# Block-sparse attention, routed experts and a feed-forward layer on one core: turning the experts' rows on VectorE in 32x32 blocks instead of on TensorE

## The chip, the core and the metric

One core of a Trainium2 chip runs the whole program in one launch. The metric is the device time of that launch in microseconds (us), here the median of three runs. The core has five engines that run their own instruction streams and wait for one another through semaphores: TensorE (PE in the profile; PEld is its loading of weights, PEq and PEldq its sequencer), VectorE (DVE), ScalarE (ACT), GpSimd (POOL) and SyncE (SP). A name with a q is the instruction queue of that engine, where DMA issues stand. On a matmul row, "p<-a,b" has the accumulation bank on the left, and then the two operands.

## The reference

Three layers follow each other. A token's attention output feeds a layer of eight experts, of which each token takes two, and their weighted sum feeds a dense layer.

```python
x = attention(q, k, v)                    # 2 x 768 tokens, 8 heads of 64 -> x: 1536 x 512
# experts: N = 1536 tokens, D = 512, E = 8, F = 1024, noisy gate, top 2
for e in range(E):
    for k in range(2):
        mask = top2[:, k] == e
        h = np.maximum(x[mask] @ w1[e], 0.0)
        out[mask] += top2_w[mask, k, None] * (h @ w2[e])
# dense: 512 -> 2048 -> 512
h = out @ w_in
return np.maximum(0.01 * h, h) @ w_out
```

All data are fp32. Each of the large products is computed as three matmuls of a high and a low part (hi x hi, lo x hi, hi x lo) of its operands, so each operand needs a high part (a rounding copy) and a low part (the difference).

## The kernel before

After the attention the 1536 x 2 pairs of token and expert are sorted by expert into tiles of 128 rows; there is room for 31 tiles (TILES), and this program goes through all of them. A tile t goes through these stages:

- **Its rows.** The first three tiles (FIRST = 3) come straight into x_first. For every later one GpSimd gathers 128 token rows by an indirect DMA into one of 7 slots of x_ring. SP stores the slot to DRAM (`store_tile`, L413) and loads it back into one of two halves of x_row (`load_row`, L408). The order of SP's queue is written out by hand: stores of tiles 3 to 9, loads of tiles 3 and 4, stores of tiles 10 to 23, and then the loads of tiles 5 and on. Each of these later loads first waits until the tile that used the same half has been turned (x_turned).
- **The turn of x.** A product needs the features on the partitions. TensorE turns the row tile with four 128x128 transposes against an identity (`turn_x`, L1422) into the bank xT_bank. ScalarE copies the bank to xT_hi (L798), VectorE subtracts to get xT_lo (`xT_out`, L1076).
- **First product.** 24 matmuls of 128x512 (L1435) of xT with the expert's w1. ScalarE applies the relu (h_row, L796), TensorE turns h with eight transposes (`turn_h`, L1427), ScalarE makes hT_hi (L801), VectorE hT_lo (`hT_out`, L1076).
- **Second product.** 24 more matmuls (L1435 too) of hT with w2. VectorE copies the result to y_row (`y_out`, L1082), and ScalarE's queue stores it.

The stages of three tiles are interleaved. For tile t TensorE first reads four entries of a table in memory (L1464, L1465: which expert's weights, and in which of two buffers, for tile t-2 and tile t), and then does the turn of x of tile t, the second product of tile t-2 (`second_of`, which waits for w2_ready, hT_lo_ready and y_ready), the turn of h of tile t-1, and the first product of tile t (which waits for xT_lo_ready). Its loop has 14 iterations of two tiles. VectorE's loop has one tile per iteration:

```python
with dve.Fori(3, TILES) as t:
    xT_out(t)
    y_out(t - 2)
    hT_out(t - 1)
```

GpSimd loads the experts' weights (stage, 512 KB each, fp32), and splits each into w_hi (L563) and w_lo (L565). `weight_piece` says which rows of w1 belong to which of the four chunks of 128 features.

Of the kernel before, what the change touches and what calls it, by code (L numbers as in the profile page):

```python
# [25 lines left out]
P = 128  # L26
# [22 lines left out]
N, DM, E, F = B * S, H * D, 8, 1024  # L49
NT = N // P  # L50
TPB = S // P
KD, KF = DM // P, F // P
TILES = (2 * N + E * (P - 1)) // P
# [4 lines left out]
FIRST = 3  # L58
FULL = 2 * N // P
RING = 7  # L60
ROWS = 2
GM = TPB * 2 * E
GT_COLS = TPB * 32
LOGITS_AT = 18
# [10 lines left out]
def build(nc, q, k, v, w_gate, w_noise, noise, w1, w2, w_in, w_out, out):  # L75
    ctx = ExitStack()
    with ctx:
# [8 lines left out]
        xs_dram = nc.dram_tensor("x_by_tile", (TILES * P, DM), F32).ap()  # L86
# [9 lines left out]
        ident = sb("ident", [P, P])  # L96
# [74 lines left out]
        with ExitStack() as room:  # L171
            x_ring = sb("x_ring", [P, RING, DM], where=room)
            x_row = sb("x_row", [P, ROWS, DM], where=room)
            x_first = sb("x_first", [P, FIRST, DM], where=room)
# [85 lines left out]
        h_bank, hT_bank, xT_bank, y_bank = p01, p23, p45[:, 0:DM], p67[:, 0:DM]  # L260
# [17 lines left out]
        def weight_piece(e, c):  # L278

            if c < KD:  # L280
                return w1[e, c * P:(c + 1) * P, :] if isinstance(e, int) else \
                    w1[bass.ds(e, 1), c * P:(c + 1) * P, :].rearrange("a p f -> p (a f)")
            r = (c - KD) * 2 * P
            if isinstance(e, int):
                return w2[e, r:r + 2 * P, :].rearrange("(a p) n -> p a n", p=P)
            return w2[bass.ds(e, 1), r:r + 2 * P, :].rearrange("o (a p) n -> p (o a) n", p=P)
# [20 lines left out]
        def is_later(count, least):  # L307

            return not isinstance(count, int) or count >= least
# [22 lines left out]
        def _(sp):  # L332
# [71 lines left out]
            def load_row(t):  # L404

                sp.wait_ge(xs_stored[(t - FIRST) % RING], 16 * ((t - FIRST) // RING + 1))
                half = (t - FIRST) % ROWS
                sp.dma_start(x_row[:, half, :], xs_dram[t * P:(t + 1) * P, :]).then_inc(x_row_loaded[half], 16)  # L408

            def store_tile(t):  # L410
                r, uses = (t - FIRST) % RING, (t - FIRST) // RING + 1
# [454 lines left out]
        def _(dve):  # L866
# [86 lines left out]
            for n in range(PAIRS):  # L953
                for g in range(GROUPS):
                    c = GROUPS * n + g
# [122 lines left out]
            def y_out(t, first=False, bank=y_bank):  # L1078
                dve.wait_ge(tiles_done, t + 2)
                if not first:  # L1080
                    dve.wait_ge(y_stored, 16 * t)
                nc.vector.tensor_copy(y_row[:], bank).then_inc(y_ready, 1)  # L1082

            def hT_out(t):
                dve.wait_ge(hT_hi_ready, t + 1)
                lo_part(hT_lo, hT_bank[:], hT_hi).then_inc(hT_lo_ready, 1)

            def xT_out(t):
                dve.wait_ge(xT_hi_ready, t + 1)
                lo_part(xT_lo, xT_bank, xT_hi).then_inc(xT_lo_ready, 1)  # L1090

            xT_out(0)
            xT_out(1)
            hT_out(0)
            xT_out(2)
            y_out(0, True)
            hT_out(1)
            with dve.Fori(3, TILES) as t:
                xT_out(t)
                y_out(t - 2)  # L1100
                hT_out(t - 1)
            dve.wait_ge(hT_hi_ready, TILES)
            lo_part(last_hT_lo, hT_bank[:], last_hT_hi).then_inc(hT_lo_ready, 1)
            y_out(TILES - 2)
# [77 lines left out]
        def _(pe):  # L1182
# [152 lines left out]
            for n in range(PAIRS):  # L1335
                c = GROUPS * n
# [74 lines left out]
            keep_warm(22, p01[:, BANK:BANK + P])  # L1411


            def turn_x(t, half=0, uses=0):
                if is_later(t, FIRST):
                    pe.wait_ge(x_row_loaded[half], 16 * uses)
                    rows = x_row[:, half, :]
                else:
                    pe.wait_ge(first_loaded[t], 16)
                    rows = x_first[:, t, :]  # L1420
                for c in range(KD):
                    last = nc.tensor.transpose(xT_bank[:, c * P:(c + 1) * P], rows[:, c * P:(c + 1) * P], ident[:])  # L1422
                last.then_inc(x_turned, 1)

            def turn_h():
# [52 lines left out]
                    between()  # L1478
                    second_product(w, range(KF // 2, KF)).then_inc(tiles_done, 1)

            def tile(t, age, half=0, uses=0):

                older = weights_of(t - 2) if age >= 2 else None
                loads, w = weights_of(t)
                if age == 0:
                    pe.wait_ge(second_lo, len(SECOND))
                turn_x(t, half, uses)
                if age == 0:
                    keep_warm(8, p01[:, BANK:BANK + P])
                if age >= 2:  # L1490
                    second_of(t - 2, older, age == 2)
                if age >= 1:
                    pe.wait_ge(h_ready, t)
                    turn_h().then_inc(h_turned, 1)
                pe.wait_ge(w1_ready, loads)
                if age == 0:
                    pe.wait_ge(xT_hi_ready, 1)
                    first_tile_product(w).then_inc(h_done, 1)
                else:
                    pe.wait_ge(xT_lo_ready, t + 1)  # L1500
                    first_product(w).then_inc(h_done, 1)

            pe.wait_ge(table_done, 1)
            for t in range(3):
                tile(t, t)
            assert FIRST == 3 and (TILES - FIRST) % ROWS == 0
            with pe.Fori(0, (TILES - FIRST) // ROWS) as j:
                for half in range(ROWS):
                    tile(ROWS * j + FIRST + half, 3, half, j + 1)
            def turn_last():  # L1510
                pe.wait_ge(h_ready, TILES)
                turn_h().then_inc(h_turned, 1)
# [95 lines left out]
```

## Time and profile before

| what | us |
|---|---|
| three runs | 779.66, 778.45, 776.06 |
| median of them | 778.45 |
| span of the profiled execution, first to last instruction | 774.9 |
| TensorE busy in that span | 752.8 |
| GpSimd busy | 368.9 |
| VectorE busy | 262.4 |
| ScalarE busy | 230.2 |

The profile is of a further execution, of which the span is known and no device time apart from it; the median of the three runs lies 3.55 us above that span. The granted TensorE clock is 1.000 over the whole span, so a duration in one stage can be held against one in another. The expert stage runs from about 116 us to 490 us.

### The profile page before, as it was taken

How to read it: one execution, taken by the hardware profiler on the slowest of the kernel's cores; microseconds unless marked ns; L12 is line 12 of the kernel's file. 1: busy time of each engine (PE TensorE's matmuls, PEld its weight loads, DVE VectorE, ACT ScalarE, POOL GpSimd, SP SyncE). 2: the span in 40 equal slices, each digit the busy share in tenths (PEclk: the TensorE clock that was granted, in tenths of full speed). 3: DMA queues.
4: the chain of work that ended last, by engine and by line, in shares of the span. 5: the costliest groups of instructions: out<-in, count | busy, mean ns of one | idle time of the engine just before them, and what ended most of it. 6: DMA issues, size and time to landing. Idle time of an engine off the chain costs nothing.

```text
span 774.9 us, 13108 instructions
## 1 busy us (share of the span) xinstructions
PE 752.8 (97%) x4507; PEld 617.3 (80%) x4508; DVE 262.4 (34%) x457; ACT 230.2 (30%) x384; POOL 368.9 (48%) x313
## 2 busy tenths in 40 slices
PE   7789899999999999999999999999999999999998
PEld 6666757878888888888888888888888888888886
DVE  2878671212121222212222121255343334332223
ACT  4677762121212222121221212144222222221221
POOL 6279827469787787879388843710100000000000
PEclk9999999999999999999999999999999999999999
DMA  9899646993544526262554512271111001010001
GB/s 177 182 224 236 230 169 190 320 343 125 189 136 114 214 79 217 95 203 95 176 165 171 182 51 73 77 247 38 41 43 45 37 11 44 0 55 0 0 1 54
DMA packets 77041, 97.74 MB, mean 126 GB/s; under 512 B 45768, under 2 KB 49008, under 8 KB 76976
## 3 DMA queue, kind: packets, MB, share of 16 engines
q1 hardware_dynamic: 58832, 45.52, 21.1%
q0 software_dynamic: 12464, 43.79, 17.5%
q10 hardware_dynamic: 5712, 7.99, 2.8%
q8 instruction: 21, 0.34, 0.2%
q14 instruction: 12, 0.10, 0.0%
HBM read 75.43 MB, written 23.59 MB: 128 GB/s over the span
## 4 chain that ended last, share of the span: by engine, by line
PE 90%; DVE 4%; ACT 2%; DMA 2%; issue 1%; ACTq 1%; POOL 0%; SPq 0%; DVEq 0%; POOLq 0%
PE p L1435 43%; PE p L1540 6%; PE p L1542 6%; PE p L1541 6%; PE p L1555 6%; PE p L1557 5%; PE p L1556 5%; PE p L1427 3%; PE p L1422 2%; DMA v_win<-in_v 2%; ACT scores L668 1%; PE p L1243 1%; DVE scores L881 1%; PE p L1264 1%; PE p L1212 1%
## 5 line engine op out<-in xcount | busy, mean ns | idle before, releaser
L565 POOL TENSOR_TENSOR w_lo<-stage,w_hi 128x1024 fp32r<-128x1024 f32 x56 | 134.1, 2395 | 4.7
L1435 PE MATMUL p<-w_hi,hT_hi 128*128 x240 | 96.5, 402 | 0.0
L1435 PE MATMUL p<-w_hi,xT_hi 128*128 x240 | 96.0, 400 | 0.3 <-DVE xT_lo L1076 0.3
L654 POOL DMA_INDIRECT y_pick<-y_by_tile,slots x20 | 19.2, 959 | 157.4 <-PE p L1527 132.4
L1435 PE MATMUL p<-w_lo,hT_hi 128*128 x240 | 93.9, 391 | 0.0
L1435 PE MATMUL p<-w_lo,xT_hi 128*128 x240 | 93.6, 390 | 0.0
L1435 PE MATMUL p<-w_hi,xT_lo 128*128 x240 | 93.5, 390 | 0.0
L1435 PE MATMUL p<-w_hi,hT_lo 128*128 x240 | 93.5, 390 | 0.0
L1540 PE MATMUL p<-f_xT_hi,w_hi 128*128 (+2 forms) x200 | 77.2, 386 | 0.8 <-DVE f_xT_lo L1120 0.8
L801 ACT CAST hT_hi<-p 128x1024 fp32r<-128x1024 f32 x30 | 30.5, 1016 | 155.5 <-PE p L1427 155.5
L1541 PE MATMUL p<-f_xT_lo,w_hi 128*128 (+2 forms) x200 | 76.2, 381 | 0.0
L1542 PE MATMUL p<-f_xT_hi,w_lo 128*128 (+2 forms) x200 | 76.2, 381 | 0.0
L1555 PE MATMUL p<-w_hi,f_hT_hi 128*128 128x512 f32 x192 | 74.8, 390 | 0.1
L1556 PE MATMUL p<-w_lo,f_hT_hi 128*128 128x512 f32 x192 | 74.7, 389 | 0.0
L1557 PE MATMUL p<-w_hi,f_hT_lo 128*128 128x512 f32 x192 | 74.7, 389 | 0.0
L1128 DVE SCALAR_TENSOR_TENSOR f_h<-p,f_h 128x512 f32<-128x512 f32 x48 | 33.1, 690 | 119.9 <-ACT f_h L831 119.9
L1076 DVE TENSOR_TENSOR xT_lo<-p,xT_hi 128x512 fp32r<-128x512 f32 x31 | 21.4, 691 | 147.9 <-ACT xT_hi L798 147.9
L796 ACT ACTIVATE h_row<-p 128x1024 f32<-128x1024 f32 x30 | 30.8, 1027 | 135.5 <-PE p L1435 129.5
L831 ACT COPY f_h<-p 128x512 f32<-128x512 f32 x48 | 28.2, 588 | 143.2 <-PE p L1542 143.2
L563 POOL TENSOR_SCALAR w_hi<-stage 128x1024 fp32r<-128x1024 f32 x56 | 59.1, 1056 | 16.9 <-DMA stage<-in_moe_w 14.2
L1082 DVE COPY y_row<-p 128x512 f32<-128x512 f32 x31 | 21.5, 693 | 116.5 <-PE p L1435 116.5
L1435 PEld LDWEIGHTS p<-w_lo,hT_hi 128*128 128x128 f32 x240 | 45.0, 188 | 9.9
(231 smaller groups left out, 1281.8 us busy)
## 6 DMA issues: line engine op xcount, KB each, us to landing
stage<-in_moe_w POOLq DMA_DIRECT2D x48, 512.0 KB, 4.5
w_land<-in_moe_w SPq DMA_DIRECT2D x16, 512.0 KB, 5.2
y_by_tile<-y_row ACTq DMA_DIRECT2D x29, 256.0 KB, 2.3
x_by_tile<-x_ring SPq DMA_DIRECT2D x28, 256.0 KB, 5.5
x_row<-x_by_tile SPq DMA_DIRECT2D x28, 256.0 KB, 3.5
v_win<-in_v SPq DMA_DIRECT2D x8, 384.0 KB, 5.9
x_tokens<-x_out SPq DMA_DIRECT2D x12, 256.0 KB, 5.6
out<-f_y SPq DMA_DIRECT2D x9, 256.0 KB, 2.0
```

What stands on the lines that cost most here:

```text
L563: pool.tensor_scalar(w_hi[:, par, cols], stage[:, c % STAGES, :], 1.0, 1.0, ALU.mult, ALU.mult).then_inc(hi_split, 1)
L565: pool.tensor_tensor(w_lo[:, par, cols], stage[:, c % STAGES, :], w_hi[:, par, cols].bitcast(F32), ALU.subtract).then_inc(lo_split, 1)
L796: nc.scalar.activation(h_row[:], h_bank[:], ACT.Relu).then_inc(h_ready, 1)
L801: nc.scalar.copy(hT_hi[:].rearrange("p c m -> p (c m)"), hT_bank[:]).then_inc(hT_hi_ready, 1)
L1128: nc.vector.scalar_tensor_tensor(out=h, in0=f_h_bank[c % 2], scalar=0.01, in1=h, op0=ALU.mult, op1=ALU.max).then_inc(f_leaky_done, 1)
L1435: last = nc.tensor.matmul(bank, a, w, start=(c == 0 and i == 0), stop=(c == left_hi.shape[1] - 1 and i == 2))
L1540: nc.tensor.matmul(to, hi, f_xT_hi[:, cols], start=(k == 0), stop=False)
L1541: nc.tensor.matmul(to, hi, f_xT_lo[:, cols], start=False, stop=False)
L1542: last = nc.tensor.matmul(to, lo, f_xT_hi[:, cols], start=False, stop=(k == KD - 1))
L1555: nc.tensor.matmul(f_y_bank[m], f_hT_hi[:, c % 2, rows], hi, start=(c == 0), stop=False)
L1556: nc.tensor.matmul(f_y_bank[m], f_hT_hi[:, c % 2, rows], lo, start=False, stop=False)
L1557: last = nc.tensor.matmul(f_y_bank[m], f_hT_lo[:, c % 2, rows], hi, start=False, stop=(c == FC - 1))
```

## The change

From the fourth tile on, x is no longer turned by TensorE. SP loads a row tile in four DMAs, one for each quarter of 128 features, so that quarter j of the features lies on the partitions 32j to 32j+31, and the four groups of 32 rows follow each other along the free axis. A single VectorE transpose then turns every 32x32 block in its place, into xT_bank. The features come out in another order: partition p of chunk c holds feature 4p + c. So the rows of w1 are loaded in that order too, and the three first tiles, which TensorE still turns, are read with a stride of four features. VectorE's transpose for tile t+1 stands behind `xT_out(t)` and ahead of `y_out(t-2)` and `hT_out(t-1)`. TensorE's loop becomes one tile per iteration, VectorE's two.

```diff
-                return w1[e, c * P:(c + 1) * P, :] if isinstance(e, int) else \
-                    w1[bass.ds(e, 1), c * P:(c + 1) * P, :].rearrange("a p f -> p (a f)")
+                return w1[e].rearrange("(p c) f -> p c f", c=KD)[:, c, :] if isinstance(e, int) else \
+                    w1[bass.ds(e, 1)].rearrange("a (p c) f -> p c (a f)", c=KD)[:, c, :]
...
-                sp.dma_start(x_row[:, half, :], xs_dram[t * P:(t + 1) * P, :]).then_inc(x_row_loaded[half], 16)
+                for j in range(QUADS):
+                    of = xs_dram[t * P:(t + 1) * P, j * P:(j + 1) * P].rearrange("(a r) d -> r a d", r=QUAD)
+                    sp.dma_start(x_row[j * QUAD:(j + 1) * QUAD, half, :].rearrange("r (a d) -> r a d", a=QUADS), of).then_inc(x_row_loaded[half], 16)
...
+            def turn_row(t, half, uses):
+
+                dve.wait_ge(x_row_loaded[half], 16 * QUADS * uses)
+                dve.wait_ge(xT_lo_ready, t)
+                nc.vector.transpose(xT_bank.rearrange("p (c a t) -> p c a t", c=KD, a=QUADS),
+                                    x_row[:, half, :].rearrange("p (a d c) -> p c a d", a=QUADS, c=KD)).then_inc(x_turned, 1)
+
             xT_out(0)
             xT_out(1)
             hT_out(0)
             xT_out(2)
+            turn_row(FIRST, 0, 1)
             y_out(0, True)
             hT_out(1)
-            with dve.Fori(3, TILES) as t:
+
+            def tile(t, half, uses):
+
                 xT_out(t)
+                if half is not None:
+                    turn_row(t + 1, half, uses)
                 y_out(t - 2)
                 hT_out(t - 1)
+
+            assert (TILES - FIRST) % ROWS == 0
+            with dve.Fori(0, (TILES - FIRST) // ROWS - 1) as j:
+                tile(ROWS * j + FIRST, 1, j + 1)
+                tile(ROWS * j + FIRST + 1, 0, j + 2)
+            tile(TILES - 2, 1, (TILES - FIRST) // ROWS)
+            tile(TILES - 1, None, 0)
...
-            def turn_x(t, half=0, uses=0):
-                if is_later(t, FIRST):
-                    pe.wait_ge(x_row_loaded[half], 16 * uses)
-                    rows = x_row[:, half, :]
-                else:
-                    pe.wait_ge(first_loaded[t], 16)
-                    rows = x_first[:, t, :]
+            def turn_x(t):
+                pe.wait_ge(first_loaded[t], 16)
                 for c in range(KD):
-                    last = nc.tensor.transpose(xT_bank[:, c * P:(c + 1) * P], rows[:, c * P:(c + 1) * P], ident[:])
+                    last = nc.tensor.transpose(xT_bank[:, c * P:(c + 1) * P], x_first[:, t, c:DM:KD], ident[:])
...
-                turn_x(t, half, uses)
+                if not is_later(t, FIRST):
+                    turn_x(t)
...
-            with pe.Fori(0, (TILES - FIRST) // ROWS) as j:
-                for half in range(ROWS):
-                    tile(ROWS * j + FIRST + half, 3, half, j + 1)
+            with pe.Fori(FIRST, TILES) as t:
+                tile(t, 3)
```

First VectorE's stream, at the entry of its loop over expert tiles; the first fence is the kernel before, whose loop body is one tile.

```order
L1098 UNCONDITIONAL_BRANCH
L1098 ISA
L1076 TENSOR_TENSOR xT_lo<-p,xT_hi 128x512 [waits xT_hi_ready]
L1081 ISA [waits tiles_done]
L1082 COPY y_row<-p 128x512 [waits y_stored]
L1076 TENSOR_TENSOR hT_lo<-p,hT_hi 128x1024 [waits hT_hi_ready]
L1098 REGISTER_ALU
L1098 COMPARE_AND_BRANCH
```

The same place of the changed kernel, from the last tile ahead of the loop to the first half of the loop's body.

```order
L1081 TENSOR_TENSOR xT_lo<-p,xT_hi 128x512 [waits xT_hi_ready]
L1101 STREAM_TRANSPOSE p<-x_row 128x512 [waits xT_lo_ready,x_row_loaded0]
L1087 COPY y_row<-p 128x512 [waits tiles_done]
L1081 TENSOR_TENSOR hT_lo<-p,hT_hi 128x1024 [waits hT_hi_ready]
L1121 UNCONDITIONAL_BRANCH
L1121 ISA
L1081 TENSOR_TENSOR xT_lo<-p,xT_hi 128x512 [waits xT_hi_ready]
L1099 ISA
L1101 STREAM_TRANSPOSE p<-x_row 128x512 [waits xT_lo_ready,x_row_loaded1]
L1084 REGISTER_ALU
L1086 ISA [waits tiles_done]
L1087 COPY y_row<-p 128x512 [waits y_stored]
```

The transpose is new on VectorE, and the copy to y_row and the subtraction to hT_lo now stand behind its wait for the row (x_row_loaded).

Next TensorE's stream at the start of a tile in its loop, between the table reads and the second product, in the kernel before.

```order
L1465 TENSOR_LOAD table
L1465 ISA x2
L1416 ISA
L1422 MATMUL p<-ident,x_row 128x128 [waits x_row_loaded0]
L1422 MATMUL p<-ident,x_row 128x128 x3
L1471 REGISTER_ALU [waits w2_ready]
L1435 ISA [waits y_ready,hT_lo_ready]
L1435 MATMUL p<-w_hi,hT_hi 128x512
```

The same place in the changed kernel.

```order
L1484 TENSOR_LOAD table
L1484 ISA x2
L1490 REGISTER_ALU [waits w2_ready]
L1454 ISA [waits y_ready,hT_lo_ready]
L1454 MATMUL p<-w_hi,hT_hi 128x512
L1454 MATMUL p<-w_hi,hT_lo 128x512
```

The four transposes and the wait for the row are gone, and the second product's wait follows the table reads directly.

Last SP's queue, where the first loads of rows stand between the stores, in the kernel before (gathered and xs_stored have one semaphore for each slot of x_ring).

```order
L413 DMA x_by_tile<-x_ring 128x512 [waits gathered6]
L408 DMA x_row<-x_by_tile 128x512 [waits xs_stored0]
L408 DMA x_row<-x_by_tile 128x512 [waits xs_stored1]
L413 DMA x_by_tile<-x_ring 128x512 [waits gathered0]
L413 DMA x_by_tile<-x_ring 128x512 [waits gathered1]
```

The same place in the changed kernel.

```order
L418 DMA x_by_tile<-x_ring 128x512 [waits gathered6]
L413 DMA x_row<-x_by_tile 32x4x128 [waits xs_stored0]
L413 DMA x_row<-x_by_tile 32x4x128 x3
L413 DMA x_row<-x_by_tile 32x4x128 [waits xs_stored1]
L413 DMA x_row<-x_by_tile 32x4x128 x3
L418 DMA x_by_tile<-x_ring 128x512 [waits gathered0]
```

The order is the same, and each load of a row is four DMAs instead of one.

## Rows read from the trace of the kernel before

**Rows 1.** The page's first part: busy us, share of the span, instructions.

```profile
PE 752.8 (97%) x4507; PEld 617.3 (80%) x4508; DVE 262.4 (34%) x457; ACT 230.2 (30%) x384; POOL 368.9 (48%) x313
```

**Rows 2.** The chain of waits, 140 to 186 and 476 to 492: start, us, what.

```profile
146.14 0.65 PE p L1422 x4
...
159.49 0.65 PE p L1422 x4
...
171.97 0.44 PE p L1422 x4
172.40 5.49 PE p L1435 x24
177.90 0.87 PE p L1427 x8
178.77 5.46 PE p L1435 x24
...
478.70 0.44 PE p L1422 x4
```

**Rows 3.** VectorE's timeline of one tile: start, us, instruction, [idle before, releaser].

```profile
173.54 0.69 DVE L1076 TENSOR_TENSOR xT_lo<-p,xT_hi 128x512 fp32r<-128x512 f32 x1 [4.72 <-ACT xT_hi L798]
178.03 0.69 DVE L1082 COPY y_row<-p 128x512 f32<-128x512 f32 x1 [3.80 <-PE p L1435]
179.86 1.23 DVE L1076 TENSOR_TENSOR hT_lo<-p,hT_hi 128x1024 fp32r<-128x1024 f32 x1 [1.14 <-ACT hT_hi L801]
```

**Rows 4.** Timeline of SP's queue, 100 to 165 us: start, us, issues.

```profile
122.22 15.60 SPq L413 DMA_DIRECT2D x_by_tile<-x_ring  x7
137.86 0.94 SPq L408 DMA_DIRECT2D x_row<-x_by_tile  x2
138.84 24.28 SPq L413 DMA_DIRECT2D x_by_tile<-x_ring  x14
163.25 0.91 SPq L408 DMA_DIRECT2D x_row<-x_by_tile  x2
```

**Rows 5.** The tile x_row: loads at 137.9 and 163.2, then all 28.

```profile
L408 SPq DMA_DIRECT2D x_row<-x_by_tile x1: 453/453/453, 137.9 to 137.9; - x1
...
DMA to landing us min/median/max: 7.4/7.4/7.4
...
L408 SPq DMA_DIRECT2D x_row<-x_by_tile x1: 381/381/381, 163.2 to 163.2; - x1
...
DMA to landing us min/median/max: 8.0/8.0/8.0
...
L408 SPq DMA_DIRECT2D x_row<-x_by_tile x28: 319/320/453, 137.9 to 454.6; - x28
...
DMA to landing us min/median/max: 2.5/3.5/8.7
```

**Rows 6.** DMA queues (packets, MB, share), 160 to 168 us, then 169 to 177.

```profile
q0 software_dynamic: 611, 2.20, 68.0%
q1 hardware_dynamic: 578, 1.06, 34.5%
...
q0 software_dynamic: 293, 1.07, 38.6%
```

**Rows 7.** Tile table's reads (ns min/median/max), and TensorE's weight-load waits, 180 to 480 us.

```profile
L1464 PEldq TENSOR_LOAD <-table x62: 297/308/1734, 116.0 to 488.5; - x62
L1465 PEldq TENSOR_LOAD <-table x62: 294/300/1005, 116.8 to 489.1; - x62
...
PEld p L1422 <- issue: 1.0, 4, 0.3
```

**Rows 8.** Groups of instructions by line and form: busy us, mean ns, idle before.

```profile
L1422 PE MATMUL p<-ident,x_first 128*128 128x128 f32 x12 | 1.8, 274 | 0.0
```

**Rows 9.** Waits of GpSimd, 180 to 500 us: us in total, times, longest.

```profile
POOL stage L518 <- PE p L1435: 12.8, 3, 11.1
POOL w_hi L563 <- DMA stage<-in_moe_w: 9.3, 4, 4.7
```

More of the change, by code:

```diff
@@ L61 @@
 ROWS = 2
+QUAD = 32
+QUADS = P // QUAD
+assert QUADS == KD
 GM = TPB * 2 * E
@@ L1479, in second_of, with tile @@
                     second_product(w, range(KF // 2, KF)).then_inc(tiles_done, 1)
-            def tile(t, age, half=0, uses=0):
+            def tile(t, age):
                 older = weights_of(t - 2) if age >= 2 else None
@@ L1505, in _ @@
                 tile(t, t)
-            assert FIRST == 3 and (TILES - FIRST) % ROWS == 0
-            with pe.Fori(0, (TILES - FIRST) // ROWS) as j:
-                for half in range(ROWS):
-                    tile(ROWS * j + FIRST + half, 3, half, j + 1)
+            assert FIRST == 3
+            with pe.Fori(FIRST, TILES) as t:
+                tile(t, 3)
             def turn_last():
```

## The prediction

> **What bounds the kernel now.** I read the page first: TensorE is busy 97% of the span [rows 1]. Then the chain of waits, in the stretch that the change touches. From 172 us on every expert tile is one chain on TensorE, with nothing between the pieces: turn of x 0.44 us (L1422), second product of an older tile 5.49, turn of h 0.87, first product 5.46 [rows 2]. That is 12.26 us per tile, and the last turn of x at 478.70 confirms it: (478.70 - 171.97) / 25 = 12.27. So whatever is taken off TensorE there comes off the end. Then I looked at who could fail to keep up: VectorE's timeline of one tile [rows 3], SP's queue and the landing of the rows of x at the start of the expert stage [rows 4, 5], the DMA queues there [rows 6], and TensorE's sequencer [rows 7].
>
> **The change part by part.**
>
> *Removed from TensorE.* 28 turns of x. From tile 6 to tile 30, 25 of them at 0.44 us each: **-11.0 us**. Those of tiles 3, 4 and 5 (0.65, 0.65 and 0.44 on the chain [rows 2]) I don't count one by one, since what sets the start of tile 5's second product is another thing, below.
>
> *Added to VectorE.* One block turn of 128x512 per tile. No row shows such an instruction. The nearest row is VectorE's copy of 128x512 from a PSUM bank to y_row, 0.69 us [rows 3]; it is the lower end. Above, four times that, 2.8 us, for the 16-byte steps in which the turn reads. I take 0.69. In steady state VectorE ends xT_lo at 173.54 + 0.69 = 174.23 and idles 3.80 us until y_row [rows 3], so either end is hidden: y_row and hT_lo (0.69 and 1.23) could still follow a turn of 174.23 + X and be done before the next second product at 172.40 + 11.82 = 184.22, as long as X is under about 8.0 us.
>
> *Moved: who waits for a row of x.* Before, TensorE alone waited for the row, just ahead of its turn. Now VectorE waits, one tile earlier, and y_row and hT_lo of the older tiles stand behind the waiting instruction. TensorE's next second product waits for both (y_ready, hT_lo_ready). From a row's landing to that product it is now turn 0.69 + y_row 0.69 + hT_lo 1.23 + some 0.3 for four hand-overs (y_row starts 0.13 after the product that it waits for ended, 177.90 to 178.03 [rows 2, 3]; an estimate) = 2.9 us.
> For most rows this costs nothing: a load is issued when the turn two tiles back is done, some 24 us ahead, and lands in 3.5 us at the median [rows 5]. Two places are different, because there SP's queue is late.
> Tile 3: its row's load is issued at 137.86, behind seven stores, and lands 7.4 us later, at 145.3 [rows 4, 5]; TensorE turned it at 146.14 [rows 2]. With 2.9 us behind the landing the second product starts at 148.2 or later, not at 146.79. This delay is swallowed by the next one.
> Tile 5: its load is issued at 163.25, behind 14 stores, and lands 8.0 us later, at 171.25: just ahead of the turn at 171.97. Now 2.9 us follow the landing. So even with an unchanged landing the second product starts at 174.15 instead of 172.40: +1.75. Upper end: each row is four issues instead of one. Rows 3 and 4 put 6 more issues of about 0.45 us in front of the stores (2.7), row 5 has 3 more of 0.38 (1.1), and the longest landing of a row is 8.7 instead of 8.0 (0.7): landing at 175.75, product at 178.65: +6.25. The issues are partly covered, as the DMA queue behind them is the slower thing; I take the middle, landing 173.4, product at 176.3: **+3.9 us**. The loads of rows 6 and on come with a tile's slack behind it.
>
> *Exposed on TensorE's sequencer.* Ahead of each tile the sequencer reads four table entries, 0.3 us each at the median and up to 1.7 [rows 7], while the array works off its queue. Now every tile is a loop end (before, every second one), and the four turns no longer give the array 0.44 us of work that needs no registers between those reads and the second product. Before, four tiles from 180 us on show the weight load late by 0.25 us, at no visible cost of a whole step [rows 7]. Lower end 0; upper end 0.25 us at all 25 tiles, 6.25. Most reads are at the median, where the slack held: I take 0.05 per tile, **+1.3 us**.
>
> *The rest, at 0.* The permuted rows of the first weights move the same bytes in the same 4 KB rows. GpSimd does wait for such loads, 9.3 us in 4 times, but it also waits 12.8 us for TensorE to free the weights, and TensorE waits for no weights from 180 to 500 us [rows 9]; if that cover were gone, a later weight would show as a wait of L1454. The strided turns of tiles 0 to 2 are 12 of 274 ns [rows 8], in a pipeline (four take 0.44 us on the chain [rows 2], 0.11 each); twice as slow would be 1.3 us. VectorE's tail of two tiles outside its loop is code, not time.
>
> **Sum.** -11.0 + 3.9 + 1.3 = -5.8 us. The profiled execution's span is 774.9 us; the median of the runs shown lies 3.55 above it, which I take for what lies around the span and leave unchanged. So 769.1 us of span, 778.45 - 5.8 = 772.65, **772.7 us**. With all lower ends -9.25 (769.2), with all upper ends +1.5 (780.0).
>
> **Rivals.**
>
> *No wait at the start* (0.1). If the rows of tiles 3 and 5 land at the median of 3.5 us, all 28 turns come off: 28 x 0.44 = 12.3 us, 766.1 us. Against it: the queues run at this rate without a gap from 160 to 168 us [rows 6], and nothing in the change thins them.
>
> *The quarters crawl* (0.17). From 160 to 168 us the stores and row loads of SP (q1) and GpSimd's loads (q0) moved 578 and 611 packets, but 1.06 and 2.20 MB [rows 6]: equal counts, half the bytes. A row was 128 packets of 2 KB, and is now 512 of 512 bytes. At 578 / 8 = 72 packets per us a row takes 7.1 us instead of 1.8, 5.3 longer: landing at 178.7, product at 181.6, +9.2. Sum -11.0 + 9.2 + 1.3 = -0.5, 778.0 us. It holds only while q0 is full; from 169 to 177 us q0 moved 1.07 MB instead of 2.20 [rows 6], half of the time nothing, which is why I don't take it.
> The Trainium skill, DMA: Bandwidth & Descriptors, Queues, rings and completion order, says that an engine goes round its queues packet by packet; the equal counts in this trace agree, and by that rule small packets lose while another queue is full.
>
> *The sequencer is the bound* (0.12). Every tile 0.25 us late: -11.0 + 3.9 + 6.25 = -0.85, 777.6 us. For it: the late weight loads stand at loop ends alone; against it: they are 4 of 13.
>
> *Slower: the block turn is slow* (0.03). From X = 8.0 us on, VectorE paces the loop and each further us costs 26. It would end on the slow side (0.5%, 3.9 us) from about X = 8.4 us, 12 times the copy's row; at X = 9 it is about 799 us. VectorE's rows of 512 elements a partition all show 0.69 us [rows 3].
> The Trainium skill, VectorE: DVE Perf Modes, speaks against the change: Rules for kernel authors sends a 128x128 turn to TensorE where PSUM may take it, and The three transpose paths gives VectorE 311 ns for a 128x128 in 32x32 blocks (16-bit). By it four make 1.24 us, an estimate, and the sum would be -5.2 (0.55 more at tile 5); no run here shows it yet.
>
> **How the numbers follow.** The forecast has 0.58; 0.03 of slower is left for the second and third rival together (-11.0 + 9.2 + 6.25 = +4.5). The forecast's own range is 769.2 to 776. To hold 8 in 10 the range goes to 767.5 below (most of the first rival stays out) and 779 above, which takes in the second and third. A median of three moves by about 0.5%, 3.9 us; the runs before spread over 3.6. Faster than 774.6: most of the forecast (0.5), the first rival, some of the second and third: 0.65. Within 0.5%: 0.29. Slower: 0.06.
>
> **What would show it.** Right: no L1422 group for x_row, a tile period of 11.8 to 11.9 us, the block turn at 0.6 to 1.3 us on VectorE and no TensorE wait for it after 190 us; one wait of TensorE for hT_lo near 146 and one near 172 us, the second product of tile 5 at 174 to 179. Wrong in the sequencer step: idle "issue" time in front of the second product at each tile. Wrong in the packets: row loads landing after 178. Wrong altogether: a wait for hT_lo or y_row in every tile.

## The result, and the profile after

The changed kernel takes 772.33 us in the median of four runs (770.75 to 772.72), the kernel before 777.93 beside it: ratio 0.9915 [0.9897, 0.9933], 5.6 us less. A second set of runs gave 771.84 against 778.58, 0.9893 [0.9865, 0.9921]. The forecast was 772.7.

The page's first part of the changed kernel, to be held against [rows 1]: TensorE does 9 us less work, VectorE 30 us more.

```profile
PE 743.8 (96%) x4395; PEld 609.0 (79%) x4396; DVE 292.8 (38%) x485; ACT 230.1 (30%) x384; POOL 368.5 (48%) x313
```

The chain of waits of the changed kernel (start, us, what), from the first loaded row to tile 6. L1454 are the products (L1435 before), L1446 the turn of h (L1427).

```profile
142.07 6.36 DMA x_row<-x_by_tile
...
149.44 0.67 DVE y_row L1087
150.11 1.13 DVE hT_lo L1081
151.25 0.15 issue
151.40 7.12 PE p L1454 x24
158.52 0.87 PE p L1446 x8
159.39 5.46 PE p L1454 x24
164.84 1.01 issue
165.86 5.73 PE p L1454 x24
171.59 0.87 PE p L1446 x8
172.46 10.95 PE p L1454 x48
183.41 0.87 PE p L1446 x8
184.28 10.90 PE p L1454 x48
```

Three things are to be seen. The turn of x is gone, and a tile is now 10.90 + 0.87 = 11.77 us where it was 12.26 [rows 2]. At tile 3 the chain leaves TensorE altogether: it goes through the landing of the row, y_row and hT_lo. And the product behind that wait takes 7.12 us instead of 5.46.

What TensorE itself waited for between 140 and 490 us (us in total, times, longest):

```profile
PE p L1454 <- DVE hT_lo L1081: 3.3, 1, 3.3
PE p L1454 <- issue: 1.0, 1, 1.0
```

The table by stretch, around that wait (stretch, length, busy us of each engine, then the granted clock, DMA share, GB/s):

```profile
149.00:151.00 2.00, 0.00 (x0) 0.00 (x0) 2.00 (x3) 0.17 (x1) 0.53 (x1) 0.98 1.02 395
151.00:153.00 2.00, 1.60 (x4) 1.32 (x5) 0.87 (x2) 1.33 (x2) 1.39 (x3) 0.50 1.03 381
153.00:155.00 2.00, 2.00 (x8) 1.57 (x7) 1.17 (x2) 0.00 (x0) 1.70 (x2) 0.67 0.72 239
155.00:158.00 3.00, 3.00 (x15) 2.47 (x14) 0.00 (x0) 0.00 (x0) 2.09 (x4) 1.00 0.90 311
```

TensorE stood idle for 3.3 us, and when it began again the granted clock was 0.50, that is 1.2 instead of 2.4 GHz, up to some point between 153 and 155 us. A second product behind an idle time takes 5.73 us at a granted clock of 1.00 (at 165.86 in the chain), so of the extra 7.12 - 5.46 = 1.66 us some 1.39 go with the lower clock, and 0.27 with the new start.

VectorE's timeline of the changed kernel, the turns of tiles 3, 5 and 7 (L1101) and what follows that of tile 5:

```profile
148.45 1.09 DVE L1101 STREAM_TRANSPOSE p<-x_row 128x512 f32<-128x512 f32 x1 [10.34 <-DMA x_row<-x_by_tile]
...
174.71 1.11 DVE L1101 STREAM_TRANSPOSE p<-x_row 128x512 f32<-128x512 f32 x1 [7.60 <-DMA x_row<-x_by_tile]
175.73 0.67 DVE L1087 COPY y_row<-p 128x512 f32<-128x512 f32 x1
176.32 1.20 DVE L1081 TENSOR_TENSOR hT_lo<-p,hT_hi 128x1024 fp32r<-128x1024 f32 x1
...
192.11 1.11 DVE L1101 STREAM_TRANSPOSE p<-x_row 128x512 f32<-128x512 f32 x1
```

The block turn takes 1.1 us. It waits for its row twice, at tiles 3 and 5, and never later. At tile 5 hT_lo ends at 177.52, and the product that needs it was due at 172.46 + 5.46 = 177.92: TensorE met it just after it was ready. SP's queue shows the issues (to be held against [rows 4]); they are eight for two rows, 3.9 us instead of 0.94:

```profile
140.50 3.91 SPq L413 DMA_DIRECT2D x_row<-x_by_tile  x8
144.45 20.38 SPq L418 DMA_DIRECT2D x_by_tile<-x_ring  x14
164.96 3.87 SPq L413 DMA_DIRECT2D x_row<-x_by_tile  x8
```

**Two stretches for every run.** Totals spread by some us from one execution to the next, so each trace is also read in its own stage. *Start* runs on TensorE's timeline from the first matmul of the turn of h of tile 1 to that of tile 4, *period* is the mean of the 25 tiles from there to the turn of h of tile 29. For the changed kernel these are 183.25 - 141.64 = 41.61, and (478.75 - 183.25) / 25 = 11.82:

```profile
141.64 1.03 PE L1446 MATMUL p<-ident,h_row 128*128 128x128 f32 x8
...
183.25 1.03 PE L1446 MATMUL p<-ident,h_row 128*128 128x128 f32 x8
...
478.75 1.03 PE L1446 MATMUL p<-ident,h_row 128*128 128x128 f32 x8
```

For the kernel before the start is 177.74 - 139.28 = 38.46:

```profile
139.28 1.03 PE L1427 MATMUL p<-ident,h_row 128*128 128x128 f32 x8
...
177.74 1.03 PE L1427 MATMUL p<-ident,h_row 128*128 128x128 f32 x8
```

| kernel | start | period | median, us | ratio to before [95%] |
|---|---|---|---|---|
| before | 38.46 | 12.27 | 777.93 | |
| before, again | 37.81 | 12.27 | 777.17 | 0.9983 [0.9964, 1.0002] |
| permuted weights alone | 38.58 | 12.30 | 778.64 | 1.0008 [0.9983, 1.0033] |
| changed | 41.61 | 11.82 | 772.33 | 0.9915 [0.9897, 0.9933] |
| changed, again | 40.61 | 11.85 | 771.84 | 0.9893 [0.9865, 0.9921] |
| tile 3 late | 41.67 | 11.83 | 773.0 | 0.9930 [0.9902, 0.9957] |
| loop late | 41.87 | 11.82 | 770.56 | 0.9892 [0.9871, 0.9913] |
| all late | 38.18 | 11.85 | 769.1 | 0.9879 [0.9861, 0.9897] |
| loop late, warm | 42.52 | 11.81 | 771.15 | 0.9895 [0.9863, 0.9927] |
| two tiles per loop | 40.27 | 11.80 | 770.33 | 0.9896 [0.9868, 0.9925] |
| one load per row | 39.96 | 11.83 | 766.83 | 0.9845 [0.9811, 0.9878] |
| turn eight times | 48.3 | 12.7 | 800.65 (one run) | |
| all late, reads split | 35.32 | 11.77 | 764.32 | 0.9827 [0.9800, 0.9853] |
| the same, two per loop | 35.32 | 11.81 | 763.46 | 0.9791 [0.9764, 0.9818] |

Start and period of a line come from one trace. Two traces of the same kernel differ by 0.65 us (before) and 1.0 us (changed) in the start, and by up to 0.03 us in the period.

### The profile page after: what moved, and what is told of

It reads as the page before. It is cut to its first block, busy times and chain, and to the rows that moved or that the text cites. A ratio compares the mean times of both kernels' runs of the same rounds, so it can differ in the third digit from the quotient of the medians.

```text
span 771.1 us, 13071 instructions
## 1 busy us (share of the span) xinstructions
PE 743.8 (96%) x4395; PEld 609.0 (79%) x4396; DVE 292.8 (38%) x485; ACT 230.1 (30%) x384; POOL 368.5 (48%) x313
## 4 chain that ended last, share of the span: by engine, by line
PE 88%; DMA 4%; DVE 3%; issue 2%; ACT 1%; POOL 1%; ACTq 0%; SPq 0%; DVEq 0%; POOLq 0%
PE p L1454 41%; PE p L1559 6%; PE p L1560 6%; PE p L1561 6%; PE p L1574 6%; PE p L1576 6%; PE p L1575 5%; PE p L1446 3%; DMA v_win<-in_v 2%; PE p L1414 1%; ACT scores L673 1%; PE p L1352 1%; PE p L1267 1%; DMA x_ring<-x_tokens,token_of 1%; DVE scores L886 1%
## 5 line engine op out<-in xcount | busy, mean ns | idle before, releaser
L1454 PE MATMUL p<-w_hi,hT_hi 128*128 x240 | 95.0, 396 | 4.4 <-DVE hT_lo L1081 3.3
L1454 PE MATMUL p<-w_hi,xT_hi 128*128 x240 | 96.0, 400 | 0.3 <-DVE xT_lo L1081 0.3
L1454 PE MATMUL p<-w_lo,hT_hi 128*128 x240 | 94.1, 392 | 0.0
L1454 PE MATMUL p<-w_hi,hT_lo 128*128 x240 | 93.9, 391 | 0.0
L1454 PE MATMUL p<-w_hi,xT_lo 128*128 x240 | 93.5, 390 | 0.0
L1454 PE MATMUL p<-w_lo,xT_hi 128*128 x240 | 93.5, 390 | 0.0
L1454 PEld LDWEIGHTS p<-w_hi,hT_hi 128*128 128x128 f32 x240 | 45.4, 189 | 16.3 <-issue 7.0
L1454 PEld LDWEIGHTS p<-w_lo,hT_hi 128*128 128x128 f32 x240 | 45.4, 189 | 9.6
```

Of the source, the lines that this page charges most:

```text
L1454: last = nc.tensor.matmul(bank, a, w, start=(c == 0 and i == 0), stop=(c == left_hi.shape[1] - 1 and i == 2))
```

## The experiments

The expectations take 41.8 for the changed kernel's start, from two views mixed; by the one view above it is 41.6.

### Where the start loses: a two by two

**Tile 3 late.** VectorE's order for tile 3 alone.

```diff
             xT_out(2)
-            turn_row(FIRST, 0, 1)
             y_out(0, True)
             hT_out(1)
+            turn_row(FIRST, 0, 1)
```

> The block turn of tile 3 alone goes behind hT_lo of tile 1 on VectorE; in the loop the order stays. Two stretches are read from each trace: the start, from TensorE's turn of h of tile 1 to that of tile 4 (38.5 us in the kernel before, 41.8 in the changed one), and the period of the tiles after it (12.27 and 11.82). Theory A (two waits that cover each other): TensorE no longer waits 3.3 us for hT_lo of tile 1 and its clock does not fall there, but the row of tile 5 still lands at its time, with 2.9 us of VectorE's work behind it: that puts the second product of tile 3 only some 0.3 us earlier than in the changed kernel. Start 41.4, whole time as the changed kernel, 772. Theory B (tile 3 alone costs): the start loses the 3.4 of waiting and the 1.9 of the slow clock, 36.5 us, and the time is about 767. Theory C (the rows land late, whatever stands behind them): nothing changes, 41.8 and 772.

**Loop late.** The order in the loop alone.

```diff
                 xT_out(t)
-                if half is not None:
-                    turn_row(t + 1, half, uses)
                 y_out(t - 2)
                 hT_out(t - 1)
+                if half is not None:
+                    turn_row(t + 1, half, uses)
```

> The other half: in VectorE's loop the block turn goes behind y_row and hT_lo of the older tiles, and tile 3's turn stays ahead of them. Theory A and B: the wait at tile 3 and the fall of the clock stay, the start is 41.5 to 41.8 us and the time 772; under A the row of tile 5 would have been met by TensorE 0.4 us early, so nothing is gained. Theory C: the same. If the time falls by 2 us or more, the wait at tile 5 stood on the path by itself, and A's reading of 0.3 us between the two is wrong.

**All late.** Both edits.

> Both: every block turn goes behind y_row and hT_lo of the older tiles. Theory A: no wait of TensorE for hT_lo at tiles 3 and 5 and no fall of its clock, so the start is 3 x 11.8 and the 1.0 us of issue that both kernels show at tile 4, 36.4 us, 5.3 less than in the changed kernel; the period stays 11.82; the time is about 767. Theory B: as with tile 3 alone, 767 as well, so this run and that one differ by 0. Theory C: no change, 772. If a first product waits for xT_lo instead, the start lies between.

Measured: 41.67 and 41.87 with one edit, as the changed kernel's 41.61; 38.18 with both. So each of the two waits hides the other, which is theory A; B and C fall. In the chain of waits of the version with tile 3 late, the wait has moved to tile 5, and its product starts at the same place behind the turn of h of tile 1 (36.1 us) as in the changed kernel (36.3):

```profile
176.92 0.67 DVE y_row L1087
177.59 1.14 DVE hT_lo L1081
178.72 0.14 issue
178.87 5.72 PE p L1454 x24
```

That trace also stood idle for 1.77 and 2.06 us under "issue" at tiles 3 and 4, where "all late" has 0.94 and 1.26. So of the 3.5 us between these two starts 1.9 are the wait at tile 5 (1.65) and the new start behind it (0.27), and 1.6 are these idle times; but the row of tile 5, ready at 33.15, would have held its product to 36.1 without them too. An early row in that one trace of "all late" (32.25) isn't the reason either: in the two versions with split reads below it was ready at 33.3 and 34.3, later than in the changed kernel (33.07), and the start is 35.32. The medians tell "all late" from "tile 3 late", but not from the changed kernel's second set or from "loop late"; the start does that.

But the version with all turns late was to come to 36.4, and came to 38.18. Its chain of waits shows where the rest is, with no engine named:

```profile
145.76 0.94 issue
146.70 5.75 PE p L1454 x24
...
158.78 1.26 issue
160.04 5.73 PE p L1454 x24
```

### The idle time under "issue"

TensorE's sequencer reads four table entries ahead of the second product. Their durations in this version between 142 and 162 us, and then between 180 and 480 us (ns, min/median/max):

```profile
L1483 PEldq TENSOR_LOAD <-table x4: 557/780/1297, 141.8 to 158.0; - x4
L1484 PEldq TENSOR_LOAD <-table x4: 337/608/765, 143.1 to 159.0; - x4
...
L1483 PEldq TENSOR_LOAD <-table x52: 295/304/841, 180.2 to 477.7; - x52
L1484 PEldq TENSOR_LOAD <-table x52: 297/300/312, 181.0 to 478.4; - x52
```

At the start of the stage a read takes twice its later time and more, and there are four in a row. That gave theory D.

**All late, reads split.** On top of the version above:

```diff
                 older = weights_of(t - 2) if age >= 2 else None
-                loads, w = weights_of(t)
...
                     turn_h().then_inc(h_turned, 1)
+                loads, w = weights_of(t)
                 pe.wait_ge(w1_ready, loads)
```

> The version with every block turn late, and TensorE's four table reads in two places: two (for tile t-2) at the start of a tile, two (for tile t) behind the turn of h, ahead of the first product. In the version without this the start took 38.2 us where I had expected 36.4; TensorE stood idle under issue for 0.9 us at tile 3 and 1.3 at tile 4, and the first matmul behind each gap came 0.3 us late. Theory D (the four reads in a row, longer while the DMA queues are full, outlast the work that the array has in store): with two reads in a row the gaps go, the start is 35.4 to 36.4, the period falls from 11.85 to 11.77 or 11.78, and the time from 769 to about 766. Rival (the gaps are code that is fetched, or another thing of the loop's start): the start stays 38.2, the period may still fall, and the time is 767 to 769.

Measured: start 35.32, which is 3 x 11.77; period 11.77; 764.32 us. Its chain of waits has nothing left but matmuls and the turn of h:

```profile
143.00 10.90 PE p L1454 x48
153.90 0.87 PE p L1446 x8
```

Single reads at the start are as slow here (six between 142 and 162 us take 0.30 to 1.58 us, 0.70 in the mean) as before (eight, 0.72 in the mean). So it is the four in a row, when each is slow, that outlast the work which the array has in store; later in the stage four of 0.30 us in a row leave no gap. Theory D holds, and the rival of fetched code falls. The edit changes the number of reads in a row and their place together, and no run parts the two. Why the reads are slow there no run tells; the DMA queues are full in that stretch, and no more than that was seen.

**Two tiles per loop**, on the changed kernel:

```diff
-            with pe.Fori(FIRST, TILES) as t:
-                tile(t, 3)
+            with pe.Fori(0, (TILES - FIRST) // ROWS) as j:
+                for half in range(ROWS):
+                    tile(ROWS * j + FIRST + half, 3)
```

> The changed kernel with TensorE's loop at two tiles per iteration again, nothing else. If the 1.3 us by which 25 periods exceed 25 x 11.77 come from the loop's ends on the sequencer (my term of 0.05 us per tile), about half goes: the period falls from 11.82 to 11.80 or 11.79, and the time by 0.6 us, less than five rounds can show. If they come from something else (single late table reads) the period stays 11.82. The start stays at 41.8 but for the 1.0 us of issue at tile 4, which would move to tile 5 or go if it is the first jump back of the loop.

The period of 11.80 is what was expected (25 periods: 0.76 us above 25 x 11.77, not 1.26). But the versions with one tile per loop lie between 0.95 ("loop late, warm") and 2.03 (changed, again) by the same sum, so one trace doesn't show that half goes with half the loop ends. Its start is not comparable: the rows of tile 3 landed 2.6 us earlier in that execution, and tile 4 had a gap of 1.88 us under issue with a slow product behind it.

**The same on the best version:**

> The best version so far (late turns, table reads in two places; start 35.3, period 11.77, 764.3) with two tiles per iteration of TensorE's loop as well. Its start is 3 x 11.77 already and its period that of the matmuls and turns of h alone, so nothing should be left for the loop: 35.3, 11.77, 764. If the time falls by more than 1 us, the loop's ends cost something that the period doesn't show.

Start 35.32; the period of 11.81 is 11.77 and one wait, of 0.84 us in all, of a first product at tile 5, whose row landed at 34.3. The medians, 763.46 and 764.32, don't tell the two apart.

### The clock

**Loop late, warm.** Ahead of TensorE's loop, on the version "loop late":

```diff
+            keep_warm(30)
             assert FIRST == 3
```

> The version whose loop alone turns late (start 41.9 us; TensorE waits at tile 3, and its second product there takes 7.3 us instead of 5.5 at half the clock), with 30 transposes of the identity on TensorE ahead of that wait, some 3.3 us of work whose result nobody reads. Theory A with the clock as its part: the product takes 5.5 to 5.8, the clock stays at 1.00, and the start falls by 1.5 to 40.4, since tile 5 no longer holds it in this version; the time falls by 1.5 from 770.6. Rival (the product is slow from something else than the idle time ahead of it, the full DMA queues for one): 7.3 and 41.9 as before.

This run doesn't test the clock. The transposes did cover the wait: they ran to 151.15, and hT_lo, which TensorE would have waited for from 147.87 on, was ready at 149.96. But they put off the table reads, and the array idled behind them. VectorE's row, and the chain of waits:

```profile
148.76 1.20 DVE L1081 TENSOR_TENSOR hT_lo<-p,hT_hi 128x1024 fp32r<-128x1024 f32 x1
```

```profile
147.87 3.28 PE p L1352 x30
151.15 1.99 issue
153.13 7.33 PE p L1454 x24
```

The slow product came all the same, behind an idle time of 2.0 us. It began at a granted clock of 1.00, and the clock fell about 1 us into it:

```profile
153.00:154.00 1.00, 0.86 (x4) 0.74 (x5) 0.00 (x0) 0.00 (x0) 0.90 (x1) 1.00 0.84 184
154.00:155.00 1.00, 1.00 (x4) 0.78 (x3) 0.00 (x0) 0.00 (x0) 0.79 (x1) 0.54 0.86 272
```

The run doesn't show what happens when no idle time stands ahead. Over the runs, the product is slow (7.1 to 7.5 us) behind idle times of 1.8 (changed, again), 1.9 ("two tiles per loop"), 2.0 (this one), 3.1 ("loop late"), 3.3 (changed) and 9.0 us ("turn eight times"). It takes 5.5 us without an idle time ahead, and 5.7, at a granted clock of 1.00, behind 0.9 and 1.3 ("all late"), 1.6 ("turn eight times"), 1.7 to 2.1 ("tile 3 late") and 2.1 ("one load per row"). So an idle time goes ahead of each fall, and its length alone doesn't settle it. The shortest of the six, in the chain of waits of the changed kernel's second trace:

```profile
150.65 7.38 PE p L1454 x24
```

### The block turn and the load of a row

**Turn eight times.**

```diff
...
+                for k in range(1, 8):
+                    nc.vector.transpose(xT_bank.rearrange("p (c a t) -> p c a t", c=KD, a=QUADS),
+                                        x_row[:, half, :].rearrange("p (a d c) -> p c a d", a=QUADS, c=KD)).then_inc(turned_more, 1)
+                    dve.wait_ge(turned_more, (t - FIRST) * 7 + k)
                 nc.vector.transpose(xT_bank.rearrange("p (c a t) -> p c a t", c=KD, a=QUADS),
```

> The changed kernel with each block turn done eight times over, one waiting for the other: some 9.6 us instead of 1.1. The prediction has the turn hidden up to about 8.0 us. From the trace after, a second product could start 4.4 us plus the turn behind the one before: 14.0 us per tile instead of 11.82, so about 55 us more over 25 tiles, 825 to 830 in all. With the prediction's own 8.0 as the limit it is 11.8 + 1.6 = 13.4, and 812. If VectorE's place in the loop doesn't matter at all (the rival that the turn has no price at any length), the period stays 11.82. At the start about 8.5 us more at tiles 3 and 5 each, partly covering each other.

VectorE's timeline of one tile (L1102 are the seven added turns, L1105 the last):

```profile
244.99 0.67 DVE L1087 COPY y_row<-p 128x512 f32<-128x512 f32 x1
...
248.66 7.94 DVE L1102 STREAM_TRANSPOSE p<-x_row 128x512 f32<-128x512 f32 x7
256.64 1.11 DVE L1105 STREAM_TRANSPOSE p<-x_row 128x512 f32<-128x512 f32 x1
257.66 0.66 DVE L1087 COPY y_row<-p 128x512 f32<-128x512 f32 x1
```

The turns take 256.64 + 1.11 - 248.66 = 9.09 us, and the tile 257.66 - 244.99 = 12.67, which is 0.90 above 11.77. So the cover ends at 9.09 - 0.90 = 8.2 us. My expectation of 14.0 was made from a wrong gap; the prediction's 8.0 stands. Its price of 26 us for each us above that gives 772.65 + 26 x 1.09 = 801, and the one run took 800.65. The rival of a turn with no price at any length falls.

**One load per row.**

```diff
-                for j in range(QUADS):
-                    of = xs_dram[t * P:(t + 1) * P, j * P:(j + 1) * P].rearrange("(a r) d -> r a d", r=QUAD)
-                    sp.dma_start(x_row[j * QUAD:(j + 1) * QUAD, half, :].rearrange("r (a d) -> r a d", a=QUADS), of).then_inc(x_row_loaded[half], 16)
+                sp.dma_start(x_row[:, half, :], xs_dram[t * P:(t + 1) * P, :]).then_inc(x_row_loaded[half], 16)
...
-                dve.wait_ge(x_row_loaded[half], 16 * QUADS * uses)
+                dve.wait_ge(x_row_loaded[half], 16 * uses)
```

> The changed kernel with each row tile loaded in one DMA of 2 KB runs as before the change, so that the block turn reads rows in another layout than it needs (the products of tiles 3 to 30 take other numbers, at the same shapes). This is the load's price alone. In the changed kernel the turn of tile 5 began 33.1 us behind the turn of h of tile 1; the landing before the change was at 32.0. If four issues and small packets make the difference, the turn now begins at 32.0, and at tile 3 at 6.0 instead of 6.8; the start is then about 40.5 instead of 41.6, and the time 771. If rows land late for other reasons (the stores ahead of them), 33.1 and 41.6 stay. If the quarters crawl between other packets as in the third rival, the gain is some 5 us.

The turns of tiles 3 and 5 began 5.61 and 31.44 us behind the turn of h of tile 1, not 6.81 and 33.07, and the start is 39.96, 1.65 us less (against the second trace of the changed kernel 0.65). That isn't yet the price of the quarters: by the same measure the row of tile 5 was ready at 31.0 to 34.3 us in the ten traces with quarters (32.5 in the mean) and at 31.1 to 32.5 in the four with one load (31.7). So the quarters cost some 0.8 us in the mean, less than single traces differ. The median fell by 5.5, which the start doesn't account for. Three of these four runs had a mean granted clock of 1.000 and took 764.13 to 767.87 us; of the changed kernel's ten runs one had, and took 767.89. So a part of the 5.5 goes with the clock, and how much comes from the load isn't shown.

### The rest

**Permuted weights alone**, on the kernel before:

```diff
-                return w1[e, c * P:(c + 1) * P, :] if isinstance(e, int) else \
-                    w1[bass.ds(e, 1), c * P:(c + 1) * P, :].rearrange("a p f -> p (a f)")
+                return w1[e].rearrange("(p c) f -> p c f", c=KD)[:, c, :] if isinstance(e, int) else \
+                    w1[bass.ds(e, 1)].rearrange("a (p c) f -> p c (a f)", c=KD)[:, c, :]
...
-                    last = nc.tensor.transpose(xT_bank[:, c * P:(c + 1) * P], rows[:, c * P:(c + 1) * P], ident[:])
+                    last = nc.tensor.transpose(xT_bank[:, c * P:(c + 1) * P], rows[:, c:DM:KD], ident[:])
```

> The kernel before with the rows of the first weights permuted, and TensorE's turns of x read with a stride of four features to fit; nothing else of the change. The prediction has it at 0: the period 12.27, the start 38.5, time as before, 778. If the strided reads slow the turns (tile 0's four took 0.72 us on the chain in the changed kernel, 0.58 before), 28 turns at up to 0.14 more give +4 us at the most. If the permuted loads of w1 come late, TensorE waits ahead of a first product, and GpSimd's wait for its stage grows from 9.3 us.

No change. The period is 0.03 us longer, the strided turn (0.47 us on the chain, 0.44 before); in the changed kernel that remains for three tiles only.

**Both kernels again**, unchanged:

> The kernel before again, as the measure of how far two sets of runs of one kernel lie apart: a ratio of 1.000, with the interval around it, the start 38.5 and the period 12.27. The attention ahead of it should end between 139 and 142 us as in the other versions, if its end does not hang on the change; if it stays at 139.3 while every version with permuted rows lies above, the loads of the weights that run under the attention are the difference.

> The changed kernel again, for the totals. The versions so far differ in their totals by some 2 us more or less than their expert stages do (one load per row: 5.5 us faster in the medians, 1.65 in the start of its stage). If this is the spread of the stages around, above all the attention ahead (the turn of h of tile 1 came between 139.2 and 142.8 us in the traces, at the same code), the changed kernel's median over more runs lies between 769 and 773, and its start again at 41 to 42 us, or at 38 to 40 in an execution in which the rows land early. If the load of a row in quarters costs more than its stage shows, the median is 772 to 773 again.

Before against before is 0.9983, so the gain is clear of what two sets differ by. The attention ahead of the experts ended, by the turn of h of tile 1, at 139.28, 140.04 and 139.35 us in the three kernels without the block turn, and between 139.2 and 142.8 in the eleven with it (141.1 in the mean). What goes with it is the granted clock: in seven of the 14 traces it fell to 0.50 somewhere between 24 and 105 us, and these seven came to the turn of h of tile 1 at 141.4 to 142.8; the seven others, four of them with the block turn, at 139.2 to 140.6. In the changed kernel's trace 1.5 of its 2.4 us opened up between 24 and 29 us: from 24 to 28 us TensorE ran 34 matmuls at a granted clock of 0.58, in the kernel before 68 at 1.00. All seven are traces of kernels with the block turn, but three traces without it are few. Of the 23 runs of the kernel before that stand beside the second set, 19 had a mean granted clock below 1.000 as well. Whether the change has a part in it is not settled.

## Why the prediction was right

Its total was right within 0.4 us, and its main mechanism was right; one term was too small, and two others came true in another way than told. That the total came so near is in part luck, as the last paragraph of this section shows.

*The turns of x off TensorE, -11.0.* Right in place, too small. The tile without anything else in the way is 11.77 us ("reads split"), so 25 x (12.27 - 11.77) = -12.5. I counted the four transposes; the second product behind them also fell from 5.49 to 5.45 us.

*The sequencer, +1.3.* Right in the sum: (478.75 - 183.25) - 25 x 11.77 = 1.25 us in the changed kernel, 2.0 in its second trace, and 0.1 with the reads split. That it hangs on the loop's ends is not shown. What I missed is that the same reads leave gaps at tiles 3 and 4, in the kernel before as well (0.37 and 0.91 us under issue ahead of the turns of x). They are worth up to 2.9 us ("all late", 38.18 - 35.32). The rival "the sequencer is the bound" had a late read at every tile, which no run shows; but at these two tiles it does bound.

*The start, +3.9.* The size was near (41.61 - 38.46 = +3.15, the second pair +2.8), and "swallowed by the next one" is what the run with tile 3 late shows. But the wait that appears in the trace is the other one. Row 5 was ready at 33.07 us behind the turn of h of tile 1, 1.1 later than before and not 2.15: the 14 stores ahead of it went out in 20.4 us instead of 24.3, which made up for the longer issues. And tile 3's delay was larger than the 1.4 us that I gave it. Its row landed 0.8 us later (6.8 us behind the turn of h of tile 1, 6.0 before), so that its product began 2.25 us later (9.76, 7.51 before); and that product took 1.66 us longer, 1.39 of it by the lower clock. So the two met at the same time, and either alone would have cost as much. A fall of TensorE's clock behind a new wait stood in no term of mine.

*The block turn.* Taken as 0.69, it is 1.09 to 1.16 us. The page VectorE: DVE Perf Modes of the Trainium skill, The three transpose paths, which gave an estimate of 1.24, was nearer than the copy's row. Hidden up to about 8 us: measured 8.2. The rule for kernel authors on that page of the Trainium skill sends a 128x128 turn to TensorE where PSUM may take it. It does not hold here, where TensorE is the bound and VectorE is idle for over 60% of the time: the move took 0.50 us off each tile, and the measurement decides.

*The rivals.* The quarters don't crawl: row 5 was ready 0.8 us later in the mean, and 3.2 at the most of any two traces, not 5.3. No wait at the start needs another order on VectorE; it is then 769, and 764 with the reads split, where I had 766.1. The slow turn is far from its limit.

*Span and time, and the luck in the total.* I took the 3.55 us between the profiled span and the median for what lies around the span. In the later executions of the kernel before it is 1.6; the profiled execution was simply some 2 us faster than the median. By the experts' stage alone the two profiles differ by +3.15 - 11.23 = -8.1 us, the second pair by -7.6, where I forecast -5.8; the medians differ by -5.6 and -6.7. Between the two spans (774.9 and 771.1 us, -3.8) the rest lies outside the stage: the attention ended 2.4 us later, and the last store landed in 4.0 us instead of 2.0. So a stage that gained 2 us more than the sum said met an attention that gave them back, and no term of mine speaks of that. The runs point the same way: four of the 23 runs of the kernel before had a mean granted clock of 1.000 and took 775.45 to 777.08, the one such run of the changed kernel 767.89, some 8 us less. It is one run.

## What to carry to other kernels

Work that is moved to an idle engine can cost nothing as long as it is short enough (here under 8.2 us) and stands behind what others wait for: here the same turn, with the same wait for its row, placed two instructions later in VectorE's stream, took 2.4 to 3.4 us off the start of the stage. When two late things cover each other, undoing either one shows nothing; undo both before you call a cause innocent. And idle time under "issue" on the engine that bounds is worth as much as a named wait: splitting four register reads into two pairs gave nearly as much (4.8 us in the medians, 4.7 by the stage) as the whole change (5.6).

## What the runs showed of the hardware

TensorE's granted clock fell to 0.50 (1.2 GHz) behind idle times of 1.8, 1.9, 2.0, 3.1, 3.3 and 9.0 us in a stage that otherwise ran at 1.00. The product behind took 7.12 to 7.46 us, 1.4 to 1.7 more than the 5.72 to 5.75 behind an idle time without a fall; and there was none behind idle times of 1.6 to 2.1 us in three traces. The block turn of 128x512 fp32 took 1.1 us on VectorE. A register read of the sequencer from the table took 0.30 us at the median and up to 1.7 us at the start of the stage. The Trainium skill, DMA: Bandwidth & Descriptors, Latency and other measured facts, has a floor of some 600 ns for a tensor load; most of these lie below it.
